# Top-k attention feeding a gated product: a new order of the turns on TensorE, a later output product, h's low part behind the masks

### What is the reference?

```python
scores = scale * np.matmul(q, k.transpose(0, 1, 3, 2))
kth = np.partition(scores, -32, axis=-1)[..., -32:-31]
scores = np.where(scores >= kth, scores, -1e9)
scores = scores - np.max(scores, axis=-1, keepdims=True)
attn = np.exp(scores)
attn = attn / (np.sum(attn, axis=-1, keepdims=True) + 1e-09)
x = np.matmul(attn, v).transpose(0, 2, 1, 3).reshape(2304, 512)
a = x @ w_a            # 512 x 1536
b = x @ w_b
out = (a * b) @ w_out  # 1536 x 512
```

### What does the change do?

TensorE's order in a slot is new. The products with v come first, then the query subtraction; the probabilities (both halves) and then the queries of unit s+3 (before: s+2) are turned in one row late in the slot, and the output product of chunk n-2, which was first in the slot, follows them (in the last slots it takes other places). To allow this the PSUM places change: queries are turned into the free columns of the two score banks, the last block of probabilities goes into bank 6, and `h_hi` has two buffers. ScalarE's order follows, with three copies of probabilities in place of two, and the copy of b's part moves from the end of a slot to behind the exponentials of the next. GpSimd subtracts h's low part one slot later, behind the masks of that slot, instead of at the end of a slot ahead of them. Of the low parts of w_out and w_b, those of the last chunks are loaded into the places of the keys and queries (`k_t`, `q_t`) once the last scores are computed; so is the h low part of the last two chunks. The query subtraction is two products of 128 columns instead of one of 256.

```diff
     LOWS = 2
+    LATE_WO = (NCH - 4, NCH - 3, NCH - 2)
+    LATE_WB = (NCH - 3, NCH - 1)
     def w_of(s, m):
...
         h = sb("h", [P, HC])
-        h_hi = sb("h_hi", [P, HC], fp32r)
+        h_hi = sb("h_hi", [P, 2, HC], fp32r)
         h_lo = sb("h_lo", [P, HC], fp32r)
...
         ps_h = ps[:, 7, P:P + HC]
-        QC = NB * P
-        ps_q = ps_t[:, QC:QC + 2 * P]
+        ps_q = ps[:, 0:2, HALF:HALF + P]
+        ps_last = ps[:, 6, HC:HC + P]
...
-        ps_first = [ps[:, 0:2, 0:HALF], ps[:, 4:6, 0:HALF]]
+        ps_first = [ps[:, 2:4, 0:HALF], ps[:, 4:6, 0:HALF]]
...
             return q_t[:, u % 2, part, D:7 * D].rearrange("p (h b c) -> p h b c", h=2, c=D)[:, :, 1:3, :]
+        def wo_low(n):
+            if n not in LATE_WO:
+                return wo_lo[:]
+            at = LATE_WO.index(n) * HB * WC
+            return k_t[:].rearrange("p k c -> p (k c)")[:, at:at + HB * WC].rearrange("p (b c) -> p b c", b=HB)
+        def wb_low(n):
+            if n not in LATE_WB:
+                return wb_lo[:]
+            at = LATE_WB.index(n) * (KB - LKB) * HC
+            return q_t[:].rearrange("p a b c -> p (a b c)")[:, at:at + (KB - LKB) * HC].rearrange("p (k c) -> p k c", c=HC)
+        def low_of_h(n):
+            if n < NCH - 2:
+                return h_lo[:]
+            at = len(LATE_WO) * HB * WC + (n - (NCH - 2)) * HC
+            return k_t[:].rearrange("p k c -> p (k c)")[:, at:at + HC]
         def row_of(u):
...
         ld_wo = sem("ld_wo")
+        ld_late = sem("ld_late")
+        ld_late_wb = [sem(f"ld_late_wb{n}") for n in range(2)]
         st_w = [sem(f"st_w{n}") for n in range(LOWS)]
...
         def is_tail(u):
...
+        def copied(u):
+            return 3 * (u + 1)
         def preps_before(u):
...
             def load_wo(n):
...
                     return
-                wait(sp, o_done, n)
                 f = n % NH * HB
-                if n < NH:
-                    stored_until(W_ORDER.index(WO0 + f + HB - 1))
-                sp.dma_start(wo_lo[:].bitcast(fp32), xs_o[f * P:(f + HB) * P, :].rearrange("(b p) c -> p b c", p=P)
-                             ).then_inc(ld_wo, 16)
+                if n not in LATE_WO:
+                    wait(sp, o_done, min(n, NCH - 1 - len(LATE_WO)))
+                    if n < NH:
+                        stored_until(W_ORDER.index(WO0 + f + HB - 1))
+                else:
+                    wait(sp, qk_done, 2 * NU)
+                sp.dma_start(wo_low(n).bitcast(fp32), xs_o[f * P:(f + HB) * P, :].rearrange("(b p) c -> p b c", p=P)
+                             ).then_inc(ld_late if n in LATE_WO else ld_wo, 16)
             def load_wb(n):
...
                     return
-                wait(sp, ab_done[1], n)
+                if n in LATE_WB:
+                    wait(sp, qk_done, 2 * NU)
+                else:
+                    wait(sp, ab_done[1], n - (n > LATE_WB[0]))
                 if n < NH:
...
                 at = n % NH * HC
-                sp.dma_start(wb_lo[:].bitcast(fp32), xs_b[:, :, at:at + HC].rearrange("k p c -> p k c")
-                             ).then_inc(ld_wb, 16)
+                sp.dma_start(wb_low(n).bitcast(fp32), xs_b[:, :, at:at + HC].rearrange("k p c -> p k c")
+                             ).then_inc(ld_late_wb[LATE_WB.index(n)] if n in LATE_WB else ld_wb, 16)
             def store_y(g):
...
                     weights(s - 1, m)
+                if n < LATE_WB[0]:
+                    load_wb(n)
+                if n >= LATE_WB[0] - 1:
+                    load_wb(n + 1)
+                if NU <= s < NU + len(LATE_WO):
+                    load_wo(LATE_WO[s - NU])
                 weights(s, 0)
-                load_wo(n - 1)
-                load_q(s + 4)
                 for b, p in V_AT.get(s, []):
                     load_v(b, p)
-                if n >= 2 and (n - 2) % NH == NH - 1:
-                    store_y((n - 2) // NH)
+                if n >= 3 and (n - 3) % NH == NH - 1:
+                    store_y((n - 3) // NH)
                 weights(s, 1)
...
                     load_k(m + 2)
-                load_wb(n + 1)
+                load_q(s + 4)
+                if n - 1 < LATE_WO[0]:
+                    load_wo(n - 1)
+                if n - 1 == LATE_WO[0]:
+                    load_wo(NCH - 1)
+            store_y(GROUPS - 1)
             sp.wait_ge(st_y, STORED[GROUPS])
...
                     wait(pe, kt_ready, n if to is ps_t else n - 1)
+                if n == 3:
+                    pe.wait_ge(s_ready, 1)
                 if n >= 4 and to is not ps_t:
...
                 wait(pe, ld_q[u % QBUF], 32 * (u // QBUF + 1))
-                if unit(u - 4):
-                    pe.wait_ge(pt_ready, 2 * (u - 4) + 2)
                 wait(pe, qt_ready, u)
-                if u > 1:
-                    wait(pe, kt_ready, parts_until(u - 3))
+                wait(pe, s_ready, 2 * (u - 2) + 2)
                 w = TAIL if is_tail(u) else P
-                for n in range(2 * P // w):
-                    last = mm(ps_q[:, n * w:(n + 1) * w], q_rows[0:w, u % QBUF, n, :, :], ident[0:w, 0:w],
-                              is_transpose=True, start=(n == 0), stop=False, skip_group_check=True)
+                for h in range(2):
+                    for at in range(0, P, w):
+                        last = mm(ps_q[:, h, at:at + w], q_rows[0:w, u % QBUF, (h * P + at) // w, :, :], ident[0:w, 0:w],
+                                  is_transpose=True, start=(at == 0), stop=False, skip_group_check=True)
                 last.then_inc(qt_done, 1)
             def q_subtract(u):
...
                 pe.wait_ge(qhi_ready, u + 1)
-                mm(ps_q, neg_ident[:], q_columns(u, 0),
-                   start=False, stop=True, skip_group_check=True).then_inc(qsub_done, 1)
+                for h in range(2):
+                    last = mm(ps_q[:, h, :], neg_ident[:], q_columns(u, 0)[:, h, :, :],
+                              start=False, stop=True, skip_group_check=True)
+                last.then_inc(qsub_done, 1)
             def qk(u, half):
...
                 if half == 0:
-                    pe.wait_ge(qt_ready, u + 1)
+                    pe.wait_ge(qt_ready, min(u + 2, NU))
                     wait(pe, kt_ready, preps_before(u))
...
                 pe.wait_ge(p_ready, 2 * u + j + 1)
-                wait(pe, pt_ready, 2 * u + j)
+                wait(pe, pt_ready, copied(u - 1))
                 a, z = PARTS_OF_ROW[j]
                 for at in range(a, z, P):
-                    last = tr(ps_t[:, at - a:at - a + P], row_of(u)[:, at:at + P], ident[:])
+                    if at == 2 * FULL * P:
+                        wait(pe, ab_copied[1], min(u + 1 - MOE0, NCH))
+                        wait(pe, kt_ready, parts_until(u + 1))
+                    to = ps_last if at == 2 * FULL * P else ps[:, 2 + j, at - a:at - a + P]
+                    last = tr(to, row_of(u)[:, at:at + P], ident[:])
                 last.then_inc(t_done, 1)
             def probs_v(u):
...
                 b, t, pairs, place = UNITS[u]
-                pe.wait_ge(pt_ready, 2 * u + 2)
+                pe.wait_ge(pt_ready, copied(u))
                 wait(pe, xlo_done, u)
...
                     wait(pe, ab_copied[which], n)
+                    if which == 1:
+                        wait(pe, pt_ready, copied(min(n + MOE0 - 1, NU - 1)))
                     if n < NH:
...
                     if which == 1 and kb >= LKB:
-                        low = wb_lo[:, kb - LKB, :]
+                        low = wb_low(n)[:, kb - LKB, :]
                         if kb == LKB:
-                            wait(pe, ld_wb, 16 * (n + 1))
+                            if n in LATE_WB:
+                                wait(pe, ld_late_wb[LATE_WB.index(n)], 16)
+                            else:
+                                wait(pe, ld_wb, 16 * (n + 1 - (n > LATE_WB[0])))
                     else:
...
                     wait(pe, y_ready, g)
-                pe.wait_ge(h_lo_ready, n + 1)
+                pe.wait_ge(h_hi_ready, n + 1)
                 if g == 0:
                     pe.wait_ge(w_lo_done, W_ORDER.index(WO0 + f + HB - 1) + 1)
-                pe.wait_ge(ld_wo, 16 * (n + 1))
+                if n in LATE_WO:
+                    pe.wait_ge(ld_late, 16 * (LATE_WO.index(n) + 1))
+                else:
+                    pe.wait_ge(ld_wo, 16 * min(n + 1, NCH - len(LATE_WO)))
+                pe.wait_ge(h_lo_ready, n + 1)
                 for b in range(HB):
...
                     high = w_hi[:, WO0 + f + b, :]
-                    for m, (x, w) in enumerate(((h_hi, high), (h_hi, wo_lo[:, b, :]), (h_lo, high))):
+                    for m, (x, w) in enumerate(((h_hi[:, n % 2, :], high), (h_hi[:, n % 2, :], wo_low(n)[:, b, :]), (low_of_h(n), high))):
                         last = mm(ps_y, x[:, cols], w, start=(f + b == 0 and m == 0), stop=(f + b == NF - 1 and m == 2))
...
             pe.wait_ge(s_vpad, 1)
```

(99 more changed lines are left out.)

### What did one profiled run look like?

The page is one execution under the profiler, slowest core; times in us unless marked ns, Lnnn a source line. Parts: engine busy times, 40 slices in busy tenths (PEclk is TensorE's granted clock), DMA queues, the critical chain, the costliest instruction groups (busy, mean ns, idle before and its releaser), DMA issues.

```text
span 862.2 us, 18109 instructions
## 1 busy us (share of the span) xinstructions
PE 814.6 (94%) x5928; PEld 734.1 (85%) x5928; DVE 781.6 (91%) x1663; ACT 660.3 (77%) x1488; POOL 442.9 (51%) x432
## 2 busy tenths in 40 slices
PE   5567889999999999999999999999999999999996
PEld 4447779989999999888999899989999999999885
DVE  7999989998899999999999999999899999999500
ACT  5878868887778888888888878887778887887621
POOL 2788844546444445555545555554544444455522
PEclk7668999999999999999999999999999999999999
DMA  5667654454554444445554444444464444434353
GB/s 133 180 187 216 216 174 136 130 147 131 148 151 138 126 141 132 128 133 159 151 156 126 145 124 135 126 142 130 131 180 129 137 135 124 135 116 124 113 175 104
DMA packets 136956, 123.87 MB, mean 144 GB/s; under 512 B 81568, under 2 KB 100000, under 8 KB 136864
## 3 DMA queue, kind: packets, MB, share of 16 engines
q1 hardware_dynamic: 136320, 122.58, 48.7%
q10 hardware_dynamic: 544, 0.13, 0.1%
HBM read 113.25 MB, written 9.44 MB: 142 GB/s over the span
## 4 chain that ended last, share of the span: by engine, by line
DVE 51%; PE 25%; issue 11%; DMA 4%; ACT 3%; POOL 3%; SPq 1%; ACTq 0%; POOLq 0%
DVE work L908 25%; DVE best L891 20%; PE ps L546 9%; DVE keep L923 6%; PE ps L574 6%; PE ps L471 3%; PE ps L511 3%; DMA wo_lo<-x_scratch 2%; PE ps L493 2%; POOL scores L828 2%; PE ps L429 2%; POOL leaving L803 1%; PE ps L443 1%; DMA x_scratch<-leaving 1%; PE ps L557 1%
## 5 line engine op out<-in xcount | busy, mean ns | idle before, releaser
L891 DVE MAX8 best<-work 128x8 f32<-128x576 f32 x432 | 303.9, 743 | 0.0
L842 POOL TENSOR_TENSOR h_lo<-h,h_hi 128x384 fp32r<-128x384 f32 x72 | 77.5, 1077 | 348.0 <-ACT h L728 348.0
L828 POOL TENSOR_TENSOR scores<-scores,keep 128x576 f32<-128x576 f32 x144 | 213.3, 1502 | 21.7 <-DVE keep L923 21.7
L908 DVE MATCH_REPLACE8 work<-best,work 128x576 f32<-128x576 f32 x288 | 212.0, 739 | 0.0
L546 PE MATMUL ps<-w_hi,x_hi 128*128 128x384 f32 x576 | 203.2, 353 | 0.6 <-ACT x_lo L708 0.6
L546 PE MATMUL ps<-w_hi,x_lo 128*128 128x384 f32 x576 | 194.1, 337 | 0.0
L675 ACT ACTIVATE scores<-scores,neg_max 128x576 f32<-128x576 f32 x144 | 111.8, 777 | 47.8 <-POOL scores L828 47.4
L546 PE MATMUL ps<-w_lo,x_hi 128*128 128x384 f32 x432 | 145.7, 337 | 0.0
L471 PE MATMUL ps<-k_t,q_t 128*128 128x288 f32 x632 | 116.7, 311 | 1.2 <-ACT scores L663 1.2
L690 ACT ACTIVATE scores<-scores,inverse 128x576 f32<-128x576 f32 x144 | 112.9, 784 | 1.1 <-DVE inverse L918 1.0
L719 ACT COPY ab<-ps 128x384 f32<-128x384 f32 x144 | 70.7, 491 | 55.9 <-PE ps L546 55.8
(11 more groups left out here) (59 smaller groups left out, 1320.4 us busy)
## 6 DMA issues: line engine op xcount, KB each, us to landing
wo_lo<-x_scratch SPq DMA_DIRECT2D x72, 768.0 KB, 4.7
wb_lo<-x_scratch SPq DMA_DIRECT2D x72, 384.0 KB, 3.3
stage<-in_w SPq DMA_DIRECT2D x36, 256.0 KB, 3.2
q_rows<-in_q SPq DMA_DIRECT2D x142, 64.0 KB, 3.2
x_scratch<-leaving SPq DMA_DIRECT2D x18, 256.0 KB, 2.7
v_rows<-in_v SPq DMA_DIRECT2D x32, 128.0 KB, 2.6
out<-stage SPq DMA_DIRECT2D x16, 256.0 KB, 3.1
k_rows_a<-in_k SPq DMA_DIRECT2D x16, 128.0 KB, 2.1
```

The lines of the kernel that those rows point to most:

```text
L828: V.tensor_tensor(row, row, keep[:, j, :], ALU.add).then_inc(mask_done, 1)
L891: ins = V.max(best[:, u % 2, j, 8 * r:8 * r + 8], src)
L908: V.match_replace(out=work[:, j, :], in_to_replace=best[:, u % 2, j, 8 * r:8 * r + 8], in_values=src, imm_value=NEG).then_inc(chain, 1)
```

### What were the times without the change?

| what | value |
|---|---|
| median of 3 runs | 865.28 us (863.9 to 866.04) |
| profiled execution, its time | 864.08 us |
| its span in the profile | 862.2 us |
| granted TensorE clock, mean | 0.97 |
| TensorE busy (PE) | 814.6 us, 94% |
| VectorE busy (DVE) | 781.6 us, 91% |
| ScalarE busy (ACT) | 660.3 us, 77% |
| GpSimd busy (POOL) | 442.9 us, 51% |
| chain that ended last, by engine | DVE 51%, PE 25%, issue 11%, DMA 4%, ACT 3%, POOL 3% |
| VectorE busy in 200-300, 300-400, 400-500, 600-700 us | 94.7, 100.0, 100.0, 94.7 us |
| TensorE busy in 100-200, then in 200-300, 300-400, 400-500, 600-700 us | 95.8, then 100.0, 99.6, 99.6, 100.0 us |
| TensorE busy in 820-840 and in 840-862 us | 19.2 us and 14.6 us |

### What was expected?

VectorE and TensorE were taken to share the limit between 100 and 800 us. From 864.1 us, 17 in the slots and 11 at the end were subtracted, given as 837 us profiled, 838 us median, range 825 to 852.

### What happened to the run time?

About level: a run takes 0.39% less time than it did.

The changed kernel takes 861.86 us (median of 11 runs, 860.84 to 862.55) against 864.2 us for the kernel before on the same chips (11 runs, 863.07 to 866.53): a ratio of 0.9961 with a 95% interval of 0.9949 to 0.9974. It is faster, but by 0.4% (by the medians 2.3 us, 0.3%) and not by the 3% of the prediction. The profiled execution has a span of 860.0 us, at a mean granted clock of 0.976.

The account below looks back on a forecast made before the run.

Parts of the forecast that it names:

- the same time: Outcome case for the whole kernel: time unchanged, given a chance of 0.03, against faster 0.91 and slower 0.06.
- the 17 us of the forecast: In the slots between 100 and 800 us: gain left of VectorE's 38.5 us after TensorE takes back its share.
- VectorE's losses: In the slots: slow mask comparisons 14.7 us, late masks, exponentials and reciprocal 23.8 us; together 38.5 us, should nearly vanish.
- TensorE takes back a bit over half: In the slots: TensorE's work does not shrink, so of VectorE's 38.5 us only 17 us remain as gain.
- its way to a slower kernel: New order makes TensorE wait for ScalarE, 0.4 us in each of 72 slots, 29 us; about 882 us; slower 0.06.
- The term for the end, 10.9 us: After VectorE's end at 809 us: w_out low-part waits of 4.84 and 4.61 us and slower last products should go.

### Why was the prediction wrong?

**What decided: TensorE's own stream already filled the slots.** The forecast was 838 us (825 to 852), and the kernel took 861.86 us against 864.2. At a margin of 2% that is the same time, to which I had given a chance of 0.03. When the kernel before keeps 24 scores instead of 32, so that a quarter of VectorE's search is gone, it gets only 5 us faster (0.9954), its chain is TensorE's for 88%, and its slots take 10.50 us without and 11.23 us with the turning of keys. The full kernel's slots took 10.56 and 11.33 us. So from unit 15 to unit 71 the kernel before was 615.3 - 611.9 = 3.4 us above TensorE's pace, and in the old order no more could be gained there by helping VectorE. Over the whole stretch before unit 71 the same cut brought about 9 us (798.8 to 789.5 us), still much less than the 17 us of the forecast.

With a third of the products for a and b left out in both kernels instead, so that TensorE has air, the same change was worth 24.5 us (854.92 to 830.42 us). In units 15 to 70 it then gained 5.9 us, where with the full work it loses 7.5 us. Half of the 24.5 us lies elsewhere, in the stretch from unit 71 on (64.1 to 51.9 us).

**VectorE's losses were named rightly, but they did not nearly vanish.** The prediction said that the mask comparison is slow beside GpSimd's subtraction for h's low part, and that the masks come late behind it, together 38.5 us. Comparisons fell from 607 to 539 ns and the idle time before the reciprocals from 23.9 to 15.1 us, together 18.6 us, which is half. Two comparisons took 1.69 us beside that subtraction and 0.93 us away from it. With this the Trainium skill agrees, "SBUF — State Buffer", section "Who interferes with whom": VectorE and GpSimd take turns on a shared port, and `tensor_scalar` is among the operations that can want it.

**The failed step: "TensorE takes back a bit over half" of 38.5 us, which leaves 17.** It left nothing up to unit 71. The 18.6 us that VectorE did gain stand against 20.9 us more of waiting for scores (25.9 us in place of 5.0), and unit 71 began at 799.8 us instead of 798.8. I had noted that TensorE was busy in nearly all of the stretches from 100 us on, and still gave it half of the loss as air, without adding up its slot. The chain of the changed kernel does that sum: 11.10 us of matmuls end to end in a slot that had taken 11.33.

Busy time alone is a blunt measure for that sum. In 300 to 400 us TensorE was busy for 99.6% in the kernel before, and still for 93.7% with a third of the products for a and b gone, while its weight loads fell from 90.1 to 78.2%. The Trainium skill, "Perfetto Trace Analysis", section "Identifying the Most-Contended Engine", says that the matmul share is no good measure of how close a kernel is to TensorE's limit, and names the share of weight loading as one of two to use instead. The traces agree: the second shows the cut more clearly.

**The new order cost TensorE 9.3 us, which the sum had put at nothing.** With 24 scores kept instead of 32 in both kernels, units 15 to 70 took 611.9 us in the old order and 621.2 us in the new. The 38 slots of them without keys bring 5.2 us of it. Such a slot rose from 10.50 to 10.66 us: the query subtraction in two matmuls and the probabilities turned in one row cost 0.26 us, and other parts gave part of it back. Another 3.3 us came in units 15 to 18 and 51 to 54, where there is a new stall of ScalarE as the units of short rows meet the turning of keys, and 0.8 us in the slots that are left. The timeline of ScalarE in unit 51 of the changed kernel:

```profile
588.43 0.70 ACT L705 CAST k_t<-ps 128x640 fp32r<-128x640 f32 x1 [2.09 <-PE ps L518]
589.02 0.78 ACT L753 ACTIVATE scores<-scores,inverse 128x576 f32<-128x576 f32 x1
589.70 0.63 ACT L726 COPY scores<-ps 128x576 f32<-128x576 f32 x1
590.22 0.60 ACT L705 CAST k_t<-ps 128x512 fp32r<-128x512 f32 x1
```

The first copy of turned keys now stands ahead of the second normalisation, and must wait until the last scores with the old keys are done. It holds up what stands behind it, and the slot takes 13.99 us. The prediction named waits for ScalarE as its way to a slower kernel, at 0.4 us in every slot; in fact they sat in a few slots. That the two key copies cause this stall is read from the trace; no run moved them.

**The term for the end, 10.9 us, was mis-sized.** It was 3.3 us (63.5 to 60.2 us from unit 71's start to the end). Two loads of the low part of w_out stood in the chain, for 4.84 and 4.61 us. What TensorE waited for them behind the last unit, in us in total, times and the longest:

```profile
PE ps L574 <- DMA wo_lo<-x_scratch: 4.9, 2, 4.5
```

During the first load TensorE went on with the chunk's products and stood idle 0.47 us. A leg of the chain is the time between two events, not idle time. The second was a wait of 4.45 us. With the 1.4 us of slower matmuls behind it that makes 6.3 us of real loss and not 10.9. And behind the second wait stood the next: with only the last low parts of w_out loaded early into free places, in the kernel before, TensorE still waited 2.3 us for h's low part and ran its last nine matmuls at the lower clock, in 3.90 us. In the changed kernel nine matmuls of an earlier chunk's output product fill this gap, and the last eighteen ran in 4.45 us. For that, work that used to be done earlier lies behind the last unit. The early loads alone took the kernel from 865.25 to 862.88 us (0.997), the whole change has a ratio of 0.9961. How much such a load costs depends on the work that covers it: with 24 scores kept the change shortened the stretch from unit 71 on by 6.0 us, and with a third of the products for a and b left out by 12.2 us.

So the result is in sum: 6.6 us sooner at unit 15, all of it and 1 us more lost by unit 71, and 3.3 us less at the end. What made the first 15 units quicker was not taken apart. The runs hint that VectorE held the old order back there: it reached unit 15 at 183.5 us, at 177.6 us with VectorE's search cut, and at 184.6 us with TensorE's products cut. Part of it may also be work of TensorE that the new order puts off, 21 matmuls or about 4 us (an estimate), which then lie behind unit 71.

The prediction's sum had a slip too: 864.1 - 17 - 11 is 836 and not 837. It does not bear on the miss.

### What carries over to other kernels?

When two engines are both busy nearly all the time, first find the pace of each one alone: cut the work of the other in a copy of the kernel and read the slots. An improvement of one engine is worth at most the distance to the pace of the other, here 3.4 us in 615, and any reordering that adds 0.16 us to the other's slot spends it. Before counting a leg of the chain as a gain, look whether the engine that waits had work during it, and which wait comes next.

A move that relieves one engine can also be a condition of the new order. When the changed kernel had its subtraction for h's low part back at the end of the slot, it took 960.07 us: the single `h_lo` buffer comes free only after the output product, which is late in the new order, and GpSimd waited 374.3 us for it with the masks behind.

### What did the runs show of the hardware?

A GpSimd subtraction of 128x384 elements slowed VectorE's comparison (a `tensor_scalar` on 128x576). In the kernel before, the comparison took 505 ns at the median. The 33 that began while that subtraction was under way took 889 ns in the mean and up to 1302 ns; the longest of all, 1544 ns, stood beside another subtraction of GpSimd (`leaving`). What was under way first decided: the 62 comparisons that had begun before a GpSimd operation joined them took at most 522 ns, as the 45 with none beside them did (at most 520). A pair took 1.69 us instead of 0.93 us. MAX8 and MATCH_REPLACE8, which have GpSimd beside them as often, kept 739 to 750 ns in the mean in both kernels.

TensorE's clock was lower after it had stood still for 4.45 us before its last product: in 856 to 858 us the granted clock was 0.50, and matmuls of 512 columns that had started 0.23 us apart started 0.42 to 0.43 us apart, the lower level of 1.2 GHz. With only the last low parts of w_out loaded early the nine last matmuls took 3.90 us after a stand of 2.3 us. In the changed kernel, with work in that gap, the clock was 1.00 in 842 to 860 us.
